# Moving edge work of a fused kernel: first statistics, last folds, weight loads around a store, token weights

## The diff under test

- VectorE takes block 0's statistics in part s = 2 of step 14 and its reciprocal roots in part s = 3; before, the statistics were in s = 4 and the roots, with the normalizing, in step 15. The store of batch 1 is issued behind the load of block 0.
- The last fold: VectorE makes the sums alone, GpSimd all of the differences and the edge row. Before, VectorE made the differences too and GpSimd the edge row.
- Weight chunks 11, 12 and 13 are loaded ahead of the store of batch 3 and chunks 14 and 15 behind it. GpSimd makes chunks 6 to 9 earlier, between its three additions for the last batch.
- The token MLP's second weights lie in other memory, are loaded late in mlp1's last block, and are split into high and low part there (ScalarE in its last chunk, VectorE likewise); before, load and split came behind mlp1's last product.

```diff
@@ -260,11 +259,12 @@
             load_v(sp, Pair(n))
-            if n in (11, 15):
-                store(sp, n // 4 - 2)
+            if n == 11:
+                store(sp, 0)
         sp.wait_ge(qk_split, 2 * PAIRS)
...
         mlp1["load_block"](sp, 0)
+        store(sp, 1)
         sp.wait_ge(u_stored[1], 32)
@@ -275,10 +275,10 @@
         mlp1["load_weights"](sp, 4, [2, 3])
-        mlp1["load_weights"](sp, 8, [0, 1, 2])
+        mlp1["load_weights"](sp, 8)
+        mlp1["load_weights"](sp, 12, [0, 1])
         store(sp, 3)
-        mlp1["load_weights"](sp, 8, [3])
-        mlp1["load_weights"](sp, 12)
+        mlp1["load_weights"](sp, 12, [2, 3])
         sp.wait_ge(u_stored[2], 32)
@@ -683,17 +683,14 @@
         dve.wait_ge(x_done, PAIRS)
+        dve.wait_ge(odd_folded, 2 * B - 1)
         x = x_of(LAST)
-        nc.vector.tensor_tensor(fold_d[:, :, cols], x[:, 0:FRONT, cols], x[:, 5:2:-1, cols],
-                                ALU.subtract).then_inc(last_differed, 1)
         nc.vector.tensor_tensor(fold_s[:, :, cols], x[:, 0:FRONT, cols], x[:, 5:2:-1, cols],
                                 ALU.add).then_inc(summed, 1)
-        dve_even(dve, LAST, 1)
         low, high = MIRROR[1]
-        dve.wait_ge(last_differed, 1)
-        dve.wait_ge(edge_made, 2 * B)
-        nc.vector.tensor_tensor(fold_d[:, :, low], fold_d[:, :, low], fold_d[:, :, high],
-                                ALU.subtract).then_inc(odd_folded, 1)
+        dve.wait_ge(summed, PAIRS)
+        nc.vector.tensor_tensor(fold_s[:, :, low], fold_s[:, :, low], fold_s[:, :, high],
+                                ALU.add).then_inc(even_folded, 1)
 
@@ -737,11 +734,13 @@
                         dve_fold(dve, Pair(n))
-            if s == 4 and k == PAIRS - 2:
+            if s == 2 and k == PAIRS - 2:
                 mlp1["early_vector"][0](dve)
+            if s == 3 and k == PAIRS - 2:
+                mlp1["early_vector"][1](dve)
             if s == 0 and k == PAIRS - 1:
                 dve.wait_ge(proj_done, 5 * PAIRS)
-                mlp1["early_vector"][1](dve)
+                mlp1["early_vector"][2](dve)
             if s == 4 and k == PAIRS - 1:
@@ -807,6 +806,24 @@
                                     ALU.subtract).then_inc(odd_folded, 1)
+
+    def pool_last_fold(pool):
+
+        cols = slice(D - 2 * DH, D)
+        pool.wait_ge(x_done, PAIRS)
+        pool.wait_ge(odd_folded, 2 * B - 1)
+        x = x_of(LAST)
+        nc.gpsimd.tensor_tensor(fold_d[:, :, cols], x[:, 0:FRONT, cols], x[:, 5:2:-1, cols],
+                                ALU.subtract).then_inc(differed, 1)
+        low, high = MIRROR[1]
+        o = fold_d[0:1, TILE_OF[0]]
+        pool.wait_ge(differed, PAIRS)
+        pool.wait_ge(even_folded, 2 * B)
+        nc.gpsimd.tensor_copy(edge[:, 0:257:256], o[:, 0:257:256])
+        nc.gpsimd.tensor_tensor(edge[:, low], o[:, low], o[:, high], ALU.add).then_inc(edge_made, 1)
+        pool.wait_ge(edge_made, 2 * B)
+        nc.gpsimd.tensor_tensor(fold_d[:, :, low], fold_d[:, :, low], fold_d[:, :, high],
+                                ALU.subtract).then_inc(odd_folded, 1)
 
@@ -860,13 +877,7 @@
             pool_step(pool, k)
-        pool.wait_ge(odd_folded, 2 * B - 1)
-        pool.wait_ge(last_differed, 1)
-        pool.wait_ge(even_folded, 2 * B)
-        low, high = MIRROR[1]
-        o = fold_d[0:1, TILE_OF[0]]
-        nc.gpsimd.tensor_copy(edge[:, 0:257:256], o[:, 0:257:256])
-        nc.gpsimd.tensor_tensor(edge[:, low], o[:, low], o[:, high], ALU.add).then_inc(edge_made, 1)
+        pool_last_fold(pool)
         pool.wait_ge(fold_split, 2 * B)
@@ -877,11 +888,12 @@
         pool_add(pool, LAST, 0)
+        mlp1["gpsimd"](pool, ((7, u_stored[2], 32),), 6, 8)
         pool_add(pool, LAST, 1)
-        mlp1["gpsimd"](pool, ((7, u_stored[2], 32),), 6, 8)
+        mlp1["gpsimd"](pool, (), 8, 10)
         pool_add(pool, LAST, 2)
         pool_row(pool, LAST)
-        mlp1["gpsimd"](pool, ((13, u_stored[3], 32),), 8)
+        mlp1["gpsimd"](pool, ((13, u_stored[3], 32),), 10)
 
@@ -1271,7 +1283,6 @@
 
-        dve_first_rstd(dve)
         for t in range(TILES):
@@ -1287,9 +1298,13 @@
 
-    return dict(sync_ident=sync_ident, load_block=lambda sp, n: sp_load(sp, Block(n // 2, n % 2)),
+    def hid_to(j):
+
+        return hid_done, nf * (NBLOCK - 1) + j
+
+    return dict(sync_ident=sync_ident, hid_to=hid_to, load_block=lambda sp, n: sp_load(sp, Block(n // 2, n % 2)),
                 load_weights=load_weights, load_early=load_early, ident=ident, sync=sync, sync_last=sync_last,
-                gpsimd=gpsimd, tensor=tensor, scalar=scalar, vector=vector, early_vector=(early_stats, early_norm),
+                gpsimd=gpsimd, tensor=tensor, scalar=scalar, vector=vector, early_vector=(early_stats, dve_first_rstd, early_norm),
                 act_weights=act_weights, stored=stored,
@@ -1300,12 +1315,12 @@
     sb = lambda n, shape, dt=F32: mem.enter_context(nc.sbuf_tensor(f"tok_{n}", shape, dt))
-    w2 = sb("w2", [128, MT, S])
-    w2_hi = sb("w2_hi", [128, MT, S], F32R)
-    w2_lo = sb("w2_lo", [128, MT, S], F32R)
-    x_one = sb("x_one", [128, KT, D])
     h_hi = sb("h_hi", [128, MT, D], F32R)
     h_lo = sb("h_lo", [128, MT, D], F32R)
+    x_one = sb("x_one", [128, KT, D])
+    w2_lo = sb("w2_lo", [128, MT, S], F32R)
+    w2_hi = sb("w2_hi", [128, MT, S], F32R)
+    w2 = sb("w2", [128, MT, S])
     x_hi = sb("x_hi", [128, KT, D], F32R)
@@ -1367,8 +1382,10 @@
 
+    def sync_middle(sp):
+        sp.dma_start(w2[:, :, :], dram["w_tok2"].rearrange("(c p) s -> p c s", p=128)).then_inc(w2_loaded, 16)
+
     def sync_low(sp):
-        sp.dma_start(w2[:, :, :], dram["w_tok2"].rearrange("(c p) s -> p c s", p=128)).then_inc(w2_loaded, 16)
         sp_load(sp, 1)
@@ -1466,14 +1483,15 @@
             act_split(act, 0, range(KT)[2 * step - 2:2 * step])
+        if step == 5:
+            act.wait_ge(w2_loaded, 16)
+            nc.scalar.copy(w2_hi[:, :, :], w2[:, :, :]).then_inc(w_rounded, 1)
         if step:
...
     def scalar(act, ahead, behind):
-        act.wait_ge(w2_loaded, 16)
-        nc.scalar.copy(w2_hi[:, :, :], w2[:, :, :]).then_inc(w_rounded, 1)
         for b in range(B):
@@ -1485,6 +1503,9 @@
                 dve_split(dve, 0, t)
+        if step == 4:
+            dve.wait_ge(w_rounded, 2)
+            nc.vector.tensor_tensor(w2_lo[:, :, :], w2[:, :, :], w2_hi[:, :, :], ALU.subtract).then_inc(w_split, 1)
         if step:
@@ -1493,8 +1514,6 @@
     def vector(dve, aside):
-        dve.wait_ge(w_rounded, 2)
-        nc.vector.tensor_tensor(w2_lo[:, :, :], w2[:, :, :], w2_hi[:, :, :], ALU.subtract).then_inc(w_split, 1)
         for b in range(B):
@@ -1506,7 +1525,7 @@
 
-    return dict(sync=sync, tensor=tensor, scalar=scalar, vector=vector, sync_high=sync_high,
+    return dict(sync=sync, tensor=tensor, scalar=scalar, vector=vector, sync_high=sync_high, sync_middle=sync_middle,
                 sync_low=sync_low, x_split=x_split, scalar_first=scalar_first, vector_first=vector_first)
@@ -1537,7 +1556,9 @@
             tok["sync_high"](sp)
-            sp.wait_ge(*mlp1["y_done"])
+            sp.wait_ge(*mlp1["hid_to"](NF1 - 4))
+            tok["sync_middle"](sp)
+            sp.wait_ge(*mlp1["hid_to"](NF1))
             tok["sync_low"](sp)
```

More of the change, by code:

```diff
@@ L171, in front @@
     differed = sem("differed")
-    last_differed = sem("last_differed")
     even_folded = sem("even_folded")
```

## What the kernel has to compute

```python
def moe_ref(x, w_ch1, w_ch2):
    X = np.fft.fft(np.fft.fft(x, axis=1), axis=2)
    u = x + np.real(X)                                    # front: folds, cosines, sines
    mu, var = mean(u), mean((u - mu) ** 2)                # first channel MLP (mlp1)
    un = (u - mu) / np.sqrt(var + 1e-6)
    return u + np.maximum(un @ w_ch1, 0) @ w_ch2

def moe2_ref(x, w_tok1, w_tok2, w_ch1, w_ch2):
    xt = x.transpose(0, 2, 1)
    u = x + (np.maximum(xt @ w_tok1, 0) @ w_tok2).transpose(0, 2, 1)   # token MLP (tok)
    return u + np.maximum(u @ w_ch1, 0) @ w_ch2                        # second channel MLP (mlp2)
```

## Where the time went without the edit

| what | value |
|---|---|
| time of the kernel before, median of 3 runs | 994.22 us (994.03 to 994.86) |
| the profiled execution | 993.24 us, span 991.4 us |
| TensorE busy with matmuls | 976.3 us (98% of the span) |
| VectorE, ScalarE, GpSimd busy | 380.3, 285.3, 181.6 us |
| granted TensorE clock, mean | 0.998 |
| TensorE idle in 190 to 260 us | front's end and block 0 of mlp1: 5.0 us, 1.21 of it in 190 to 200 us |
| first block's statistics on VectorE | 185.56 to 188.33 us |
| first block's reciprocal roots on VectorE, 11 small operations | 188.96 to 191.13 us |
| end of mlp1 on TensorE | about 624 us |

### Its profile

How to read it: one execution, slowest core, us unless ns; L and a number is a source line. 1 busy time by engine, 2 the same in 40 slices (tenths; PEclk the granted TensorE clock), 3 DMA queues, 4 the chain that set the end, 5 groups by cost and what they waited for, 6 DMA issues and landing times.

```text
span 991.4 us, 17316 instructions
## 1 busy us (share of the span) xinstructions
PE 976.3 (98%) x7275; PEld 879.4 (89%) x7275; DVE 380.3 (38%) x758; ACT 285.3 (29%) x573; POOL 181.6 (18%) x159
## 2 busy tenths in 40 slices
PE   8999999999999999999999999999999999999998
PEld 6999999888899999899899999788999999999997
DVE  6998888851421322313213213463121212121211
ACT  6865756633311111111111112353111111111110
POOL 3653555369500000000000000136000000000000
PEclk9999999999999999999999999999999999999999
DMA  7232241435310010010100300695010101000000
GB/s 230 80 111 55 74 130 48 165 110 166 108 64 1 1 64 1 1 63 0 37 26 0 105 7 1 208 322 197 1 64 1 64 1 51 13 33 30 32 1 32
DMA packets 48398, 66.88 MB, mean 67 GB/s; under 512 B 22864, under 2 KB 23888, under 8 KB 48208
## 3 DMA queue, kind: packets, MB, share of 16 engines
q1 hardware_dynamic: 46608, 59.69, 18.6%
q10 hardware_dynamic: 1728, 6.29, 1.7%
HBM read 47.10 MB, written 18.87 MB: 67 GB/s over the span
## 4 chain that ended last, share of the span: by engine, by line
PE 73%; POOL 2%; DMA 1%; DVE 1%; ACT 0%; issue 0%; SPq 0%; POOLq 0%
PE mlp_y L1086 11%; PE mlp_y L1087 11%; PE mlp_hid L1073 11%; PE mlp_hid L1071 11%; PE mlp_hid L1072 11%; PE mlp_y L1085 11%; PE mlp_turn_in L1056 1%; PE tok_y L1387 1%; PE tok_y L1389 1%; PE tok_y L1388 1%; POOL mlp_w_lo L1033 1%; DMA mlp_w_raw<-in_w_mlp 1%; PE tok_hid L1389 1%; PE tok_hid L1388 1%; PE tok_hid L1387 1%; DMA tok_w<-in_w_tok 0%
## 5 line engine op out<-in xcount | busy, mean ns | idle before, releaser
L1204 DVE SCALAR_TENSOR_TENSOR mlp_h_lo<-mlp_hid,mlp_h_hi 128x384 fp32r<-128x384 f32 x168 | 93.7, 558 | 465.1 <-ACT mlp_h_hi L1121 465.0
L1071 PE MATMUL mlp_hid<-mlp_ut_hi,mlp_w_hi 128*128 128x384 f32 x672 | 229.1, 341 | 0.5 <-POOL mlp_w_lo L1033 0.5
L1121 ACT ACTIVATE mlp_h_hi<-mlp_hid 128x384 fp32r<-128x384 f32 x168 | 82.7, 492 | 502.9 <-PE mlp_hid L1073 502.9
L1073 PE MATMUL mlp_hid<-mlp_ut_hi,mlp_w_lo 128*128 128x384 f32 x672 | 226.5, 337 | 0.0
L1072 PE MATMUL mlp_hid<-mlp_ut_lo,mlp_w_hi 128*128 128x384 f32 x672 | 225.4, 335 | 0.0
L1085 PE MATMUL mlp_y<-mlp_w_hi,mlp_h_hi 128*128 128x512 f32 x504 | 197.3, 391 | 3.0 <-DVE mlp_h_lo L1204 2.9
L1087 PE MATMUL mlp_y<-mlp_w_hi,mlp_h_lo 128*128 128x512 f32 x504 | 199.4, 396 | 0.0
L1086 PE MATMUL mlp_y<-mlp_w_lo,mlp_h_hi 128*128 128x512 f32 x504 | 198.9, 395 | 0.0
L1033 POOL TENSOR_TENSOR mlp_w_lo<-mlp_w_raw,mlp_w_hi 128x1024 fp32r<-128x1024 f32 x26 | 61.7, 2395 | 402.9 <-ACT mlp_w_hi L1282 381.6
L1071 PEld LDWEIGHTS mlp_hid<-mlp_ut_hi,mlp_w_hi 128*128 128x128 f32 x672 | 126.3, 188 | 6.6 <-issue 1.2
L1072 PEld LDWEIGHTS mlp_hid<-mlp_ut_lo,mlp_w_hi 128*128 128x128 f32 x672 | 126.3, 188 | 5.2
(11 more groups left out here) (146 smaller groups left out, 1081.9 us busy)
## 6 DMA issues: line engine op xcount, KB each, us to landing
mlp_u<-u_scratch SPq DMA_DIRECT2D x12, 768.0 KB, 4.6
mlp_w_raw<-in_w_mlp SPq DMA_DIRECT2D x14, 512.0 KB, 5.2
mlp_w_raw<-in_w_mlp ACTq DMA_DIRECT2D x12, 512.0 KB, 6.0
v<-in_v SPq DMA_DIRECT2D x16, 320.0 KB, 3.6
qk<-in_kT SPq DMA_DIRECT2D x16, 288.0 KB, 4.1
qk<-in_qT SPq DMA_DIRECT2D x15, 288.0 KB, 4.2
u_scratch<-x_all SPq DMA_DIRECT2D x4, 1024.0 KB, 4.9
x_scratch<-mlp_u SPq DMA_DIRECT2D x5, 768.0 KB, 3.6
```

The lines of the kernel that those rows point to most:

```text
L1071: nc.tensor.matmul(out, w_hi[:, j, col], hi, start=(c == 0), stop=False)
L1073: last = nc.tensor.matmul(out, w_lo[:, nf - 1 - j, col], hi, start=False, stop=(c == DC - 1))
L1121: nc.scalar.activation(h_hi[:, j % 2, :], hid[j % 2][:, 0:BT], ACT.Relu).then_inc(h_rounded, 1)
L1204: nc.vector.scalar_tensor_tensor(out=h_lo[:, j % 2, :], in0=hid[j % 2][:, 0:BT], scalar=0.0, in1=h_hi[:, j % 2, :], op0=ALU.max, op1=ALU.s ...
```

## Measured

Run time stayed within half a per cent, down by 0.44%.

| | before | changed |
|---|---|---|
| median | 994.22 us (5 runs, 992.97 to 994.86) | 989.68 us (5 runs, 989.62 to 990.11) |
| ratio, 95% interval | 1 | 0.9956 (0.9941 to 0.9971) |
| span of the profiled execution | 991.4 us | 987.9 us |
| granted TensorE clock, mean | 0.998 | 1.000 |

The change makes the kernel faster by 4.54 us by these medians (interval 2.9 to 5.9 us). The two traces differ by 3.5 us. The kernel before scatters: its median was 993.18 us over 24 runs that accompanied four of the experiments and 993.22 us over 14 that accompanied the other two. Against those the changed kernel is 3.5 us faster. So 3.5 us is the size to explain, and the other 1 us is scatter of the kernel before.

What follows compares the result with a forecast made beforehand. TensorE, busy 976.3 of 991.4 us, was taken as the bound. Terms 1.5 + 1.0 + 0.5 + 0.95 - 0.2, some 3.7 us, with about 0.3 us returning as other waits, gave 990.8 us, range 989.8 to 992.3 us.

Steps and rivals of the forecast that it cites:

- The weights: First MLP's first block: chunk 11 loaded before the fourth store wins 1.0 us, GpSimd's earlier low part of chunk 8 0.5 us.
- About 0.3 us of other waits: Across the kernel: of the some 3.7 us won, about 0.3 us will turn up as other waits.
- collision of store and loads: Later store against loads of chunks 14 and 15: ScalarE waits; two 3 us waits give 996.5 us; chance of slower 0.03.
- The last fold: Block 0's first product: its low part can follow two VectorE sums, 1.5 us back; GpSimd's fold ends about 205.7 us.
- The token weights: Token MLP: splitting its second weights leaves the path of the first token product, 0.95 us back.
- The early statistics: Turned input's 1.2 us wait goes, but 2.15 us of roots cost about 1.4 us at a bank; perhaps 0.2 us lost.

## Afterwards

### Why the prediction was right or wrong

The forecast was 990.8 us, range 989.8 to 992.3, faster. The direction was right. The measured 989.68 us lies 0.12 us below the range. By the forecast 3.4 us were to be won. The first medians give 4.54 us, because the kernel before was slow in its five runs (994.22 us; 993.2 us in 38 later ones); the two traces give 3.5 us, and 0.56 us of that arises at the start, in instructions that the change does not touch. About 3 us belong to the change. The sum came close because errors cancelled: the waits that went away gave more than forecast, the fold gave less, and a new wait took 1.04 us.

**The main cause of the gain** is that TensorE, busy for 98% of the span before, lost three waits (0.46 us for a low part of the weights and 1.02 us behind a late weight load, both in the first MLP's first block, and 0.95 us at the token MLP's second product) and had a fourth, at the last fold, cut from 1.85 to 1.09 us. Undone one at a time in the changed kernel (989.68 us), the last fold as before gives 991.63 us, the token weights 991.03 us and the order of the weight loads 990.92 us. Taken from runs with a mean clock of 1.000 alone, the three cost 1.34, 1.35 and 0.99 us, and undoing the earlier statistics wins 0.46 us: 3.2 us in all. Such runs of the kernel before and of the changed one lie 3.4 us apart (15 runs of the kernel before) or 2.8 us (6 others).

- *The weights: 1.0 us from chunk 11, 0.5 us from GpSimd's order.* The mechanism was right. ScalarE waited 7.49 us for a load queued behind the fourth store, and the activation behind it held TensorE; with the load ahead of the store the wait is zero. In the traces the stretch won 2.2 us (0.2 at chunk 6, 0.69 at chunk 8, 1.29 at chunk 11). With the order put back TensorE again waited 0.62 us behind chunk 11's load and 0.4 us for chunk 8's low part.
- *About 0.3 us of other waits.* This term was mis-sized: one new wait alone is 0.78 us and cost 1.04 us. Reordered, GpSimd makes five low parts in a row, 11.82 us. VectorE's operation on the second block's variances, 0.17 us otherwise, started among them and ended with the last, after 6.46 us. The low part of chunk 10's hidden units stood behind it on VectorE, and TensorE waited for that. With GpSimd made to pause before its fourth, the operation took 1.74 us, the wait of TensorE vanished and the kernel took 988.77 us. The forecast looked for a collision of store and loads at this place; none came. The page "SBUF — State Buffer" of the Trainium skill, section "SBUF: two separate sides", says that GpSimd and VectorE share a pair of ports, that VectorE wants it for operations in a two-port mode or with two inputs in SBUF, and that one of them holds it for a whole instruction. The trace agrees that VectorE stands still while GpSimd works; but it stood through three ends of GpSimd's instructions, at about 253.9, 256.3 and 258.7 us, and was let in only at the last.
- *The last fold: 1.5 us.* The step that failed is that VectorE's two sums are soon done and the low part can follow them. In the kernel before each took 0.55 us, and the 1.5 us needs about that. In the trace the second took 1.26 us and GpSimd's difference 1.40 in place of 1.02 us, as they would if the two engines took turns. VectorE also started 0.62 us late, at a semaphore for GpSimd's previous fold that the change itself adds. So the wait shrank from 1.85 to 1.09 us, 0.76 us. GpSimd's last difference ended at 206.36 us, not at the forecast 205.7 us, which held up nothing. A wait of 0.44 us for a transform bank, at 223 us, also went, unforeseen; each trace with the old fold has it and none with the new, and its cause stays open. With the old fold alone put back TensorE lost about 1.2 us over both places.
- *The token weights: 0.95 us.* Right: the wait is gone from the trace and the lead grew by 1.19 us; with load and split put back it is 0.9 us again.
- *The early statistics win nothing, perhaps lose 0.2 us.* The mechanism was right, the loss somewhat larger. VectorE had hardly any idle time there, so 2.15 us of roots moved ahead of the operation that frees a transform bank. TensorE waited 1.16 us for it (forecast 1.4) and no longer 1.21 us for the turned input, and came out of the stretch 0.3 us worse. With the statistics alone put back the kernel took 989.33 us, and about 0.5 us less than the changed kernel where the start is left out.
- *Not in the forecast: the start.* In the profiled run of before the granted clock fell to 0.50 between 7.2 and 10.7 us and stayed at 1.00 in the changed kernel's; at 53 us the changed kernel led by 0.56 us. Four more warming matmuls in the kernel before did not help: 993.50 us. In variants of the changed kernel with the same start the mean clock was below 1.000 in 18 of 38 runs, so this part is not counted to the change.

### What to carry to other kernels

Where the matmul engine is busy for 98% of the time, list its waits one by one and follow each to the instruction that stood in front of its producer; a load queued behind a store and a small operation behind another engine's long one are both found so. When work is moved to GpSimd to free VectorE, reckon with the two taking turns on operations between buffers in SBUF, and leave GpSimd a pause wherever VectorE has a small operation that others wait for, or that stands ahead of one that they wait for. An engine without idle time makes nothing earlier by a new order; it only chooses who waits. To price a part of about 1 us, set the same matmuls of two traces side by side: the start alone moved these runs by up to 0.7 us.

### What was not expected of the hardware

- A VectorE operation on 128x2 elements took 6.46 us beside a row of five GpSimd operations of 2.39 us, though three of these ended in between or with it. In the kernel before, in a row of GpSimd operations that started one behind the other too, the same operation was let in after 1.74 us, at the end of the second. What decides this was not found. Another small one, `scalar_tensor_tensor` on 128x3 from SBUF, took 2.32 us in place of 0.16 us at 260.68 us, until GpSimd's next low part had ended; a reciprocal on 128x10 at 192.13 us, with GpSimd's low parts going on, took its 0.22 us. Operations that read PSUM beside it, such as the low part of the hidden units, kept their 0.56 us.
- The granted clock fell to 0.50 for 3.5 us in the profiled start of before, after a wait of 1.85 us, and stayed at 1.00 in the changed kernel after one of 1.64 us. With the weight order put back it fell too, after 1.86 us (0.72 on average in 6 to 12 us), and with the fold put back it stayed, after 1.43 us. But with the statistics put back it fell at about 8.9 us although the wait ahead of the first projection was 1.14 us, so the length of that wait alone does not tell whether it falls.
